# Pooled attention and a Mish feed-forward: a reordered start, sums before copies on VectorE, x copied by VectorE

## The diff under test

Five things are done at once.

- Before anything else TensorE makes 24 transposes of the identity into the ring banks, which nobody reads.
- One of the two small loads of the first pair's query tail goes from ScalarE's queue to the head of the sync queue.
- The first tile waits for the first third of the transposed queries alone; the other two thirds are transposed and kept behind the first scores and exponentials. In later pairs the wait is split in the same way. The second pair's keys and queries are transposed in steps 3 to 8, where it was 1, 2, 4 and 3, 5, 7.
- VectorE takes the row sums ahead of its copy of the transposed tile, and it copies x out of `o_ps`, which ScalarE did.
- A `hidden` unit stands at the head of its step instead of the end: the first ahead of the values of step 144. The second moves from the end of step 146 to the head of step 147, the same place in TensorE's order.

```diff
+    FIRST_QUERIES = {0: 1, 2: 2, 6: 3}
+    WARM = 24
     K_AT = [1, 2, 4]
     Q_AT = [3, 5, 7]
+    FIRST_K_AT = [3, 4, 5]
+    FIRST_Q_AT = [6, 7, 8]
...
-        HIDDEN_AT = [N_TILES, N_TILES + 2]
+        HIDDEN_AT = [N_TILES, N_TILES + 3]
...
+            load_q_tail(sp, 0, 0)
             load_k(0, (0,))
...
                 if r % 9 == 0:
                     pe.wait_ge(k_done, 3 * (p + 1))
-                    pe.wait_ge(q_done, 3 * (p + 1))
+                if r % 9 in FIRST_QUERIES:
+                    pe.wait_ge(q_done, 3 * p + FIRST_QUERIES[r % 9])
...
+            for n in range(WARM):
+                pe.transpose(ring[n % 3][:, 0:PART], ident[:], ident[:])
             for i in range(3):
                 turn_keys(i)
-            for i in range(3):
+            turn_queries(0)
+            scores(0)
+            for i in range(1, 3):
                 turn_queries(i)
 
             for step in range(STEPS):
-                if step < N_TILES:
+                if 0 < step < N_TILES:
                     scores(step)
+                if step in HIDDEN_AT:
+                    hidden(HIDDEN_AT.index(step))
                 for u, j in visits(step):
                     values(u, j)
                 turn(step)
-                if step in HIDDEN_AT:
-                    hidden(HIDDEN_AT.index(step))
...
             def w_out_hi_part(n):
+                act.wait_ge(x_done, UNITS)
                 act.wait_ge(w_out_loaded[n], 16)
...
-            load_q_pair(act, 0)
+            load_q_main(act, 0)
+            load_q_tail(act, 0, 1)
             load_k_half(act, 0, 1)
             for i in range(3):
                 keep_keys(i)
-            for i in range(3):
-                keep_queries(i)
+            keep_queries(0)
...
                     exps(step, 1)
-                for u, j in visits(step):
-                    if j == len(VISITS[u % 2]) - 1:
-                        keep_x(u)
+                if step == 0:
+                    keep_queries(1)
+                    keep_queries(2)
...
+            def keep_x(u):
+                b, g = divmod(u // 2, HP)
+                dve.wait_ge(pv_done, 2 * visits_through(u))
+                c0 = b * MAIN + u % 2 * 2 * PART
+                last = dve.tensor_copy(xT[:, g, c0:c0 + 2 * PART], o_ps[:, 0:2 * PART])
...
                     max_tile(step)
+                if 0 <= step - SUM_LAG < N_TILES:
+                    sum_tile(step - SUM_LAG)
+                for u, j in visits(step):
+                    if j == len(VISITS[u % 2]) - 1:
+                        keep_x(u)
                 if 0 <= step - LAG < N_TILES:
                     keep_turned(step - LAG)
-                if 0 <= step - SUM_LAG < N_TILES:
-                    sum_tile(step - SUM_LAG)
```

More of the change, by code:

```diff
@@ L80, in prep_of @@
             return None, 0
[L81 to L84, removed]
+        k_at, q_at = (K_AT, Q_AT) if step >= 9 else (FIRST_K_AT, FIRST_Q_AT)
+        if step % 9 in k_at:
+            return "keys", 3 * p + k_at.index(step % 9)
+        if step % 9 in q_at:
+            return "queries", 3 * p + q_at.index(step % 9)
         return None, 0
@@ L366, in load_k_half, with load_q_main, load_q_tail @@
             eng.dma_start(k_raw[rows, t:KB, 1, :], k_d[p, 0, rows, t:KB]).then_inc(k_loaded, 16)
-        def load_q_pair(eng, p):
+        def load_q_main(eng, p):
             eng.dma_start(q_raw[:].rearrange("p a i x d -> p a (i x d)"), q_main_d(p)).then_inc(q_loaded, 16)
-            for h in range(2):
-                eng.dma_start(q_tail[h * TAIL:(h + 1) * TAIL].rearrange("p x d -> p (x d)"),
-                              q_tail_d(p, h)).then_inc(q_loaded, 16)
+        def load_q_tail(eng, p, h):
+            eng.dma_start(q_tail[h * TAIL:(h + 1) * TAIL].rearrange("p x d -> p (x d)"),
+                          q_tail_d(p, h)).then_inc(q_loaded, 16)
         block = ctx.enter_context(nc.Block())
@@ L384, in load_q @@
                 wait(sp, q_summed, p)
-                load_q_pair(sp, p)
+                load_q_main(sp, p)
+                for h in range(2):
+                    load_q_tail(sp, p, h)
             def load_v(p):
@@ L734, in keep_turned @@
                 act.activation(turned_to(r, j), turned_from(r, j), ACT.Copy).then_inc(kept_act, 1)
[L736 to L744, removed]
             def w_in_hi_part(n):
@@ L849, in keep_turned @@
                 dve.tensor_copy(turned_to(r, 1), turned_from(r, 1)).then_inc(kept_dve, 1)
+            def keep_x(u):
[3 more added lines that the diff above has]
+                last = dve.tensor_copy(xT[:, g, c0:c0 + 2 * PART], o_ps[:, 0:2 * PART])
+                if u % 2 == 1:
+                    c0 = TAIL0 + b * TAIL
+                    last = dve.tensor_copy(xT[:, g, c0:c0 + TAIL], o_ps[:, 2 * PART:width(u)])
+                last.then_inc(x_done, 1)
             def w_in_lo_part(n):
```

## The program it belongs to

```python
q_pool = q.reshape(B, H, S // 2, 2, D).mean(axis=3)       # B 4, H 8, S 1152, D 64
scores = scale * q_pool @ k.transpose(0, 1, 3, 2)         # 576 x 1152 for each head
attn   = exp(scores - max); attn = attn / (attn.sum(-1) + 1e-9)
x      = (attn @ v).transpose(0, 2, 1, 3).reshape(2304, 512)
h      = x @ w_in                                          # 512 x 2048
g      = h * tanh(log1p(exp(h)))                           # Mish
out    = g @ w_out                                         # 2048 x 512
```

## Where the time went without the edit

| | |
|---|---|
| time, median of 3 runs (lowest to highest) | 880.12 us (879.2 to 880.88) |
| the profiled execution, its own time | 880.2 us |
| its span in the trace | 877.9 us |
| TensorE matmuls busy | 852.1 us, 97% of the span |
| ScalarE / VectorE / GpSimd busy | 473.4 / 454.1 / 396.9 us |
| mean granted TensorE clock | 0.993 of full speed |
| share of TensorE in the chain that ended last | 91% |
| longest single wait of TensorE | 8.5 us, for the first keys |

### Its profile

The page is one execution under the profiler, slowest core; times in us unless marked ns, Lnnn a source line. Parts: engine busy times, 40 slices in busy tenths (PEclk is TensorE's granted clock), DMA queues, the critical chain, the costliest instruction groups (busy, mean ns, idle before and its releaser), DMA issues.

```text
span 877.9 us, 19365 instructions
## 1 busy us (share of the span) xinstructions
PE 852.1 (97%) x7406; PEld 610.4 (70%) x7406; DVE 454.1 (52%) x976; ACT 473.4 (54%) x1245; POOL 396.9 (45%) x484
## 2 busy tenths in 40 slices
PE   5899999999999999999999999999999999999998
PEld 3566656666666665555556688888888888888996
DVE  2777877778777877888783433311121112111210
ACT  4889988998899988888883421220012001200121
POOL 1889988898888988898784000000000000000000
PEclk8999999999999999999999999999999999999999
DMA  7922231222313232122100500010001000100011
GB/s 155 254 56 75 64 83 42 69 69 71 82 30 83 59 80 61 51 64 48 28 3 1 192 1 1 1 48 1 1 1 48 1 1 1 48 1 1 1 49 25
DMA packets 92315, 42.67 MB, mean 49 GB/s; under 512 B 77632, under 2 KB 83776, under 8 KB 92224
## 3 DMA queue, kind: packets, MB, share of 16 engines
q1 hardware_dynamic: 90576, 40.55, 17.7%
q10 hardware_dynamic: 1648, 0.89, 0.5%
HBM read 36.70 MB, written 4.72 MB: 47 GB/s over the span
## 4 chain that ended last, share of the span: by engine, by line
PE 91%; DVE 2%; ACT 2%; POOL 2%; issue 1%; DMA 1%; SPq 0%; ACTq 0%; POOLq 0%; DVEq 0%
PE o_ps L626 17%; PE s_ps L518 16%; PE ring L561 8%; PE s_ps L650 8%; PE s_ps L651 7%; PE s_ps L652 7%; PE ring L672 5%; PE ring L673 5%; PE ring L671 5%; PE ring L572 3%; PE o_ps L672 2%; PE o_ps L671 2%; PE o_ps L673 2%; PE ring L566 1%; ACT probs L718 1%
## 5 line engine op out<-in xcount | busy, mean ns | idle before, releaser
L464 POOL TENSOR_TENSOR probs<-probs,factor 128x1152 f32<-128x1152 f32 x144 | 303.6, 2108 | 11.3
L718 ACT ACTIVATE probs<-s_ps,neg_max 128x576 f32<-128x576 f32 x288 | 211.8, 744 | 41.5 <-DVE neg_max L831 39.0
L831 DVE TENSOR_REDUCE neg_max<-s_ps 128x1 f32<-128x576 f32 x288 | 205.4, 752 | 13.1 <-PE s_ps L518 11.6
L518 PE MATMUL s_ps<-kT,qT 64*128 64x288 f32 (+1 forms) x1280 | 187.5, 430 | 7.5 <-ACT probs L718 6.5
L773 ACT ACTIVATE t_sb<-s_ps 128x1024 f32<-128x1024 f32 x36 | 36.9, 1026 | 252.9 <-PE s_ps L652 252.9
L626 PE MATMUL o_ps<-pT,v 128*64 128x320 f32 (+1 forms) x1152 | 170.8, 418 | 2.5 <-ACT pT L734 2.1
L882 DVE CAST g_hi<-t_sb 128x1024 fp32r<-128x1024 f32 x36 | 25.0, 694 | 264.1 <-PE ring L673 261.7
L561 PEld LDWEIGHTS ring<-ident,probs 64*128 64x128 f32 x2304 | 109.5, 138 | 64.5 <-issue 60.6
L849 DVE COPY pT<-ring 128x512 f32<-128x512 f32 x144 | 99.5, 691 | 88.7 <-PE ring L561 87.2
L734 ACT ACTIVATE pT<-ring 128x512 f32<-128x512 f32 (+1 forms) x288 | 126.4, 440 | 27.8 <-PE ring L561 24.2
L626 PEld LDWEIGHTS o_ps<-pT,v 128*64 128x64 f32 x1152 | 70.6, 136 | 87.2 <-ACT pT L734 56.8
(11 more groups left out here) (56 smaller groups left out, 945.8 us busy)
## 6 DMA issues: line engine op xcount, KB each, us to landing
v<-in_v_dram SPq DMA_DIRECT2D x32, 288.0 KB, 3.9
q_raw<-in_q_dram SPq DMA_DIRECT2D x15, 512.0 KB, 3.5
k_raw<-in_k_dram SPq DMA_DIRECT2D x62, 80.0 KB, 2.5
w_in_raw<-in_moe_w_in_dram SPq DMA_DIRECT2D x8, 512.0 KB, 8.1
w_out_raw<-in_moe_w_out_dram SPq DMA_DIRECT2D x8, 512.0 KB, 5.8
out_dram<-o_sb SPq DMA_DIRECT2D x16, 256.0 KB, 2.3
k_raw<-in_k_dram SPq DMA_DIRECT2D x62, 64.0 KB, 2.5
q_tail<-in_q_dram SPq DMA_DIRECT2D x30, 32.0 KB, 3.3
```

The costliest lines, as they stand in the source:

```text
L464: pool.tensor_tensor(pieces, pieces, by, ALU.mult).then_inc(p_ready, 1)
L518: last = pe.matmul(dst, qT[p % 2][rows, q_cols(g, n)], kT[p % 2][rows, k_cols(g, half, j)], start=True, stop=True)
L718: act.activation(probs[r % N_P][:].rearrange("p (a c) -> p a c", a=2)[:, :, j * PW:(j + 1) * PW], scores_of(j), ACT.Exp, bias=neg_max[:, r ...
L831: dve.reduce_max(neg_max[:, r % N_S, j:j + 1], scores_of(j), axis=AX.XY, negate=True).then_inc(max_done, 1)
```

## Timing with the edit

Change in run time: +1.4%.

The changed kernel takes 891.77 us (median of 4 runs, 891.46 to 894.03) against 879.66 us for the kernel before (879.02 to 880.88): ratio 1.0141, 95% interval 1.0121 to 1.0162. The span of the profiled execution grew from 877.9 to 892.2 us, by 14.3 us; the one profiled after was the slowest of the four, 894.03 us, so this is more than the 12.1 us between the medians.

What follows compares the result with a forecast made beforehand. The prediction took TensorE to bound nearly all of the kernel. Its terms, 1.7 + 0.6 x 1.6 - 0.6 + 0.4, summed to about 2.5 us saved, giving 877.6 us, range 875.3 to 879.8.

Steps and rivals of the forecast that it cites:

- the rival: VectorE, in the follow-ups: the copies of x overfill it; giving them back to ScalarE brings 876 to 881 us; no chance given.
- Taking the sums earlier can't shorten the body: Body of attention, from 46 us on: TensorE is busy 9.99 of 10 us, so earlier sums gain nothing.
- The start: First 30 us: keys about 0.5 us earlier, one third of the queries about 1.2 us more; first scores 1.7 us sooner.
- The 0.6 us taken off for packing the second pair's transposes: Steps 3 to 8: packing these transposes there loads ScalarE and gives back about 0.6 us.
- the term of 0.6 x 1.6 us: At 24 to 26 us: early transposes keep the clock up, saving 1.6 us over some four steps; chance 0.6.
- The seam: At 465 us: TensorE waits 1.37 us for a copy; the hidden unit now ahead of it saves only 0.4 us.
- The way named for a slower end: Early transposes bring half clock onto key transposes and first scores, doubling their time; packed steps cost too: about 882 us.

## Review

### Why the prediction was wrong

The prediction was 877.6 us, faster by 2.5; the kernel took 891.77, slower by 12.1.

**The main cause, which the prediction did not have.** In the last steps of attention VectorE makes x_lo and w_in_lo for the feed-forward layer: what is left of x and w_in when a copy of them in the type fp32r is subtracted. Taking the row sums ahead of the copy on VectorE makes GpSimd start its 2.11 us normalizing before these subtractions, and a subtraction that starts meanwhile does not finish until normalizing is over. The eight subtractions of x_lo went from a median of 0.405 us to 2.215, the twelve of w_in_lo from 0.406 to 1.501. In the kernel before, three of the twelve w_in_lo subtractions met normalizing too (2.12, 1.17 and 2.06 us). Wherever the collided ones began, in both kernels they ended 0.27 to 0.29 us after normalizing did, so the duration only says how early they started. With the sums alone moved in the kernel before, the time was 889.80 us; with the sums alone put back in the changed kernel, 879.23; with the subtractions moved right behind the reciprocal and all else left changed, 874.16. The kernel before took 879.51 us beside these. Load was the rival: with the copies of x given back to ScalarE the time stayed at 892.19.

The sizes fit. In steps 137 to 143 of the changed kernel the two engines take turns: normalizing from 446.83 to 448.94, the subtraction to 449.22, VectorE's maxima, minimum, sum and reciprocal to 451.00, and normalizing again at 451.36. A step takes 4.52 us, where the kernel before took 19.16 / 6 = 3.19 us, and TensorE, from 446 to 473 us, is busy for 20.0 of 27 us. Six steps with 1.33 us more each are 8.0 us of the loss.

The Trainium skill has this: the GPSIMD Engine Reference, section Specifications, says that GpSimd's interfaces to SBUF are shared with VectorE and contend with VectorE instructions that have two SBUF inputs, and Trainium Architecture — The Big Picture, section What this means for kernel authors, calls it an exclusive lock, not a split of bandwidth. The trace agrees: a subtraction with two inputs in SBUF is held to the end of a 2.11 us instruction that isn't itself slowed, while the copy of the tile, whose input is in PSUM, took 0.69 us beside normalizing (444.09 before) as it did clear of it, and VectorE's row sum, with one input in SBUF, 0.15 us in either place.

**"Taking the sums earlier can't shorten the body" was wrong in both directions.** The prediction argued from TensorE being busy 9.99 of 10 us. The sums alone in the old kernel gained 2.46 us from step 13 to step 103 (ten pairs, 0.25 us each), so a TensorE that the profile shows busy throughout is not evidence that nothing can be won; where in the step that quarter of a microsecond came from was not isolated. Far worse, with TensorE as the limit the move was taken to be harmless; what was not asked is what else on VectorE runs beside the work that the sums set free.

**The start: the mechanism held, the gain did not last.** Moving one query load off ScalarE's queue and waiting for one third of the queries were to bring the first scores 1.7 us sooner; they came 1.51 sooner (11.73 instead of 13.24). Of that the keys came 0.27 us earlier (8.23 instead of 8.50, where 0.5 was expected). In the three other kernels profiled with this start the keys came at 7.88 to 7.93 us and the first scores at 11.22, 10.34 and 10.29. In the changed kernel the lead reached 3.58 us at step 3 and was gone by step 12, when it was 1.68 us behind. GpSimd's program has the third pair's query sum at that place, and its wait for the load grew from 0.89 to 4.67 us: the sum began at 40.92 us, 40.37 before, so arriving early was arriving to wait. With the sums back behind the copy the lead of 2.51 us at step 9 still turned to 0.74 behind at step 12, and the two kernels with the earliest scores had 3.84 and 4.71 us at step 9 and 0.95 and 0.79 at step 12. The step that failed is counting a lead at the start as a gain at the end without following it to the next load. The 0.6 us taken off for packing the second pair's transposes into steps 3 to 8 is worked out from no row, and no run isolates it.

**The clock: the term of 0.6 x 1.6 us has no support.** The 24 early transposes were to keep the clock up at 24 to 26 us. They took 4.29 us (5.7 were expected) and ended 2.42 us before the keys came. The granted clock from 24 to 26 us was 0.50 in the changed kernel, as in the kernel before, and 0.80, 1.00 and 0.50 in the three other kernels with these transposes. In the old kernel with the sums alone moved, with no early transposes at all, it was 1.00 in every stretch read up to 50 us. Nothing here ties the early transposes to the clock at that place.

At the key transposes the runs disagree among themselves. Nine of them took 2.15 us in the kernel before, at a granted clock of 1.00, with TensorE idle until then. Behind the 24 early transposes they took 1.20 us at 1.00 in two kernels, and 2.18 us at 0.50 and 2.00 at 0.56 in the changed kernel and the one with the sums put back. The two at 1.00 are those whose first scores came at 10.34 and 10.29 us. One execution of each was profiled, so what the early transposes do to the clock stays open.

**The seam: 0.4 us gained was expected, 4.24 were lost.** The prediction did see that the `hidden` unit, now first at the seam, needs the last piece of x_lo behind VectorE's copies, but it did not have this piece growing longer: it took 1.77 us instead of 0.41. TensorE's wait at the seam, where attention ends and the feed-forward layer begins, went from 1.37 to 4.22 us, and the unit ran at half clock (granted 0.50, 1.2 of 2.4 GHz) from 476 to 482 us. The loss takes both changes. With the sums back behind the copy, the unit still waited 1.50 us for x_lo and the seam neither gained nor lost (0.96 us behind at step 143, 1.0 at the end); with the sums alone moved, and the unit in its old place, the seam lost nothing either (8.68 behind, 8.7 at the end).

**The way named for a slower end was not the one.** It was half clock pulled onto the key transposes and first scores, with about 882 us. The granted clock did fall on the key transposes, yet they took no longer than before (2.18 us against 2.15), and the first scores still came 1.51 us early.

### What to carry to other kernels

Before an instruction is moved so that another engine gets its input sooner, list what the first engine will be doing while the other one works: here a two-input VectorE instruction of 0.41 us became 2.2 us because it then fell beside a 2.11 us GpSimd instruction on SBUF. Look for one instruction that takes several times longer with the same shape, and see on which other engine's instruction its end hangs; then place it in the gap, as the 0.40 us right behind the reciprocal did (874.16 us against 891.77). And a lead won at the start counts only as far as the next load on which some engine waits in program order.

### What the runs showed of the hardware

- A VectorE subtraction that began during GpSimd's normalizing ended 0.27 to 0.29 us after it, whether it took 0.98 or 2.27 us in the changed kernel, while normalizing stayed at 2.11 us. GpSimd's next small product, issued as the subtraction went through, took 0.38 us instead of 0.20.
- The reverse shows too: where a subtraction had begun first (410.65 us in the changed kernel, 409.30 with the sums alone moved), it took 0.46 and 0.42 us, and normalizing took 2.16 and 2.32.
- TensorE busy 99.9 of 100 us still left 0.25 us in each pair of heads, some 28 us, to be won by an earlier row sum.
- A granted clock of 1.00 did not always mean the same speed: the nine key transposes took 2.15 us at 1.00 in the kernel before, where TensorE had been idle until 8.50, and 1.20 us at 1.00 in two kernels where it had made 24 transposes from 1.52 us on. In two others with the same 24 transposes the granted clock was 0.50 and 0.56 there, and they took 2.18 and 2.00 us.
